# The first pair of heads scored in plain fp32 from k and q on both row halves

**Profiler page.** How to read it: one execution, slowest core, us unless ns; L and a number is a source line. 1 busy time by engine, 2 the same in 40 slices (tenths; PEclk the granted TensorE clock), 3 DMA queues, 4 the chain that set the end, 5 groups by cost and what they waited for, 6 DMA issues and landing times.

```text
span 999.3 us, 23051 instructions
## 1 busy us (share of the span) xinstructions
PE 984.2 (98%) x8952; PEld 816.4 (82%) x8952; DVE 570.4 (57%) x1171; ACT 464.6 (46%) x881; POOL 382.5 (38%) x298
## 2 busy tenths in 40 slices
PE   7999999999999998999999999999999999999998
PEld 7777777777777776689999999888888888888898
DVE  5788888888888877788584948554213112121121
ACT  4788888888888876854242513222112011111110
POOL 5777777777777786530000005285000000000000
PEclk9999999999999999999999999999999999999999
DMA  5644444444444433310000001142001001000010
GB/s 174 195 120 119 118 118 118 118 118 118 118 118 118 118 92 100 126 39 2 1 1 1 1 1 41 37 138 64 1 1 43 1 1 42 0 24 18 0 43 22
DMA packets 34476, 65.57 MB, mean 66 GB/s; under 512 B 6272, under 2 KB 15360, under 8 KB 34432
## 3 DMA queue, kind: packets, MB, share of 16 engines
q1 hardware_dynamic: 33984, 64.37, 22.6%
q10 hardware_dynamic: 448, 0.56, 0.2%
HBM read 42.93 MB, written 4.72 MB: 48 GB/s over the span
## 4 chain that ended last, share of the span: by engine, by line
PE 93%; DVE 1%; POOL 1%; issue 1%; DMA 1%; ACT 1%; SPq 1%; ACTq 0%; DVEq 0%; POOLq 0%
PE ps L833 18%; PE ps L835 18%; PE ps L834 18%; PE ps L779 15%; PE ps L767 12%; PE ps L710 8%; PE ps L750 1%; PE ps L751 1%; PE ps L752 1%; PE ps L885 1%; DMA k_over<-kl 1%; DVE prob L1339 1%; POOL prob L595 0%; PE ps L839 0%; DMA k_two<-in_k 0%
## 5 line engine op out<-in xcount | busy, mean ns | idle before, releaser
L595 POOL TENSOR_SCALAR prob<-prob,rsum 128x1152 f32<-128x1152 f32 x144 | 178.4, 1239 | 100.0 <-DVE rsum L1348 100.0
L1339 DVE TENSOR_SCALAR_CACHE_REDUCE prob<-ps 128x1152 f32<-128x1152 f32 x128 | 173.8, 1358 | 69.7 <-PE ps L767 62.1
L1112 ACT ACTIVATE prob<-prob,nmax 128x1152 f32<-128x1152 f32 x144 | 181.2, 1258 | 8.7 <-DVE prob L1339 3.4
L779 PE MATMUL ps<-pT,v_sb 128*64 128x288 f32 x1152 | 171.2, 420 | 0.0
L1584 DVE SCALAR_TENSOR_TENSOR f_l<-ps,f_h 128x512 fp32r<-128x512 f32 (+1 forms) x60 | 38.3, 638 | 222.4 <-ACT f_h L1284 222.4
L1284 ACT ACTIVATE f_h<-ps 128x512 fp32r<-128x512 f32 (+1 forms) x60 | 33.3, 555 | 254.8 <-PE ps L835 254.8
L1101 ACT ACTIVATE pT<-ps 128x512 f32<-128x512 f32 (+1 forms) x288 | 111.9, 435 | 68.9 <-PE ps L710 60.2
L767 PE MATMUL ps<-k_over,q_over 64*128 64x288 f32 x744 | 132.1, 310 | 1.3 <-DMA k_over<-kl 1.3
L767 PEld LDWEIGHTS ps<-k_over,q_over 64*128 64x128 f32 x744 | 102.7, 186 | 27.8 <-DVE prob L1339 25.8
L710 PE MATMUL ps<-ident,prob 64*128 64x64 f32 x2592 | 105.8, 223 | 4.0 <-POOL prob L595 3.0
L710 PEld LDWEIGHTS ps<-ident,prob 64*128 64x128 f32 x2592 | 101.2, 139 | 8.4 <-issue 8.4
(11 more groups left out here) (159 smaller groups left out, 2170.5 us busy)
## 6 DMA issues: line engine op xcount, KB each, us to landing
q_raw<-in_q SPq DMA_DIRECT2D x16, 640.0 KB, 5.0
k_raw<-in_k SPq DMA_DIRECT2D x16, 576.0 KB, 4.0
v_sb<-in_v SPq DMA_DIRECT2D x32, 288.0 KB, 2.9
k_over<-kh SPq DMA_DIRECT2D x31, 144.0 KB, 2.5
k_over<-kl SPq DMA_DIRECT2D x31, 144.0 KB, 2.6
out_x<-xT SPq DMA_DIRECT2D x4, 1024.0 KB, 4.1
q_over<-qh SPq DMA_DIRECT2D x31, 128.0 KB, 2.3
q_over<-ql SPq DMA_DIRECT2D x31, 128.0 KB, 2.3
```

Of the source, the lines that this page charges most:

```text
L595: g.tensor_scalar(sl, sl, rsum[:, s:s + 1], 0.0, ALU.mult, ALU.add).then_inc(norm_done, 1)
L779: ins = te.matmul(ps[PH * c:PH * c + PH, ACC_BANK, 0:n], v_sb[:, a, j, :], pT[:, a, j, c * n:c * n + n], start=(j == 0), stop=(j == KB - 1))
L1112: sc.activation(sl, sl, ACT.Exp, scale=-1.0, bias=nmax[:, s:s + 1], accum_out=esum[:, s:s + 1]).then_inc(exp_done, 1)
L1339: ve.tensor_scalar(prob[:, PROB_BUF[s], :].rearrange("p (c n) -> p c n", c=SCORE_BANKS), ps[:, b0:b0 + SCORE_BANKS, 0:CK], -SCALE, BIG, AL ...
```

**Old kernel.**

| | before |
|---|---|
| median of 3 runs | 999.11 us (998.91 to 1000.69) |
| profiled execution, its own time | 1001.16 us |
| its span | 999.3 us |
| TensorE busy | 984.2 us (98%) |
| mean granted clock | 0.996 |
| sum of q on both halves, VectorE | 4.11 us, for 0.43 us |
| first score product | 7.37 us |
| VectorE takes step 0 | 9.52 us |
| VectorE takes the tail, step 4 | 20.32 us |
| VectorE takes step 5 | 24.58 us |
| GpSimd subtracts kl of the second pair | 29.38 us, for 2.65 us |
| first score product of the second pair | 37.30 us |
| TensorE waits after 38 us until the attention is done | 3.9 us |

**Reference program.**

```python
def _attn_ref(q, k, v):            # 4 batches, 8 heads, seq 1152, head_dim 64, fp32
    B, H, S, D = q.shape
    factor = 2
    scale = 1.0 / np.sqrt(D)
    q_pool = q.reshape(B, H, S // factor, factor, D).mean(axis=3)
    scores = scale * np.matmul(q_pool, k.transpose(0, 1, 3, 2))
    scores = scores - np.max(scores, axis=-1, keepdims=True)
    attn = np.exp(scores)
    attn = attn / (np.sum(attn, axis=-1, keepdims=True) + 1e-09)
    return np.matmul(attn, v).astype(np.float32)

def reference(...):
    attn_out = _attn_ref(**attn_kwargs)
    x = attn_out.transpose(0, 2, 1, 3).reshape(B, S, H * D)
    x = _moe_ref(x=x, ...)         # gelu(x @ w_in), layer norm, w_sg over the sequence, gate, w_out
    return _moe2_ref(x=x, ...)     # token mixing w_tok1, w_tok2, channel mixing w_ch1, w_ch2
```

**Patch.** Both heads of the first pair are scored as plain fp32 products, from k and q loaded to both row halves: the tiles `k_two_b`, `q_two_b` and `q_tail` are new, lie in memory that the second pair's tiles use later or that is free at the start, and only q's two neighbours are added up. The first pair's split parts, its copies over to the other half and its own k_raw and q_raw loads are left out. Its tail is computed in two turns of four products, each with one head's 64 rows. The second pair's q and k are loaded right behind, and split and copied over in a different order. The warm-up loop on TensorE has four rounds instead of six, and the turns of the identity in step 4 are nine in all. The waits of the later pairs count from other numbers and order the same work.

```diff
+        ctx01 = ExitStack()
+        k_two_b = sb(ctx01, "k_two_b", [P, S])
+        sb(ctx01, "beside_k_two_b", [P, S])
+        q_two_b = sb(ctx01, "q_two_b", [P, 2, 4 * P])
+        sb(ctx01, "beside_q_two_b", [P, 2 * S - 8 * P + 2 * QC])
+        q_tail = sb(ctx01, "q_tail", [P, 2, P])
+        ctx01.close()
...
-        kh_two = sb(ctx0, "kh_two", [P, S], F32R)
-        kl_two = sb(ctx0, "kl_two", [P, S], F32R)
-        qh_two = sb(ctx0, "qh_two", [P, 4 * P], F32R)
-        ql_two = sb(ctx0, "ql_two", [P, 4 * P], F32R)
...
+        q_two_b_sum = prob[:, PROB_BUF[NS - 1], 0:4 * P]
+        q_tail_sum = prob[:, PROB_BUF[NS - 1], 4 * P:QC]
...
             eng.dma_start(q_two[rows, :, 2 * P:4 * P], q[0, 0:PH, :, 2 * P:4 * P]).then_inc(q_rest_in, 16)
+            eng.dma_start(q_tail[rows], q[0, rows, :, 4 * P:QC]).then_inc(q_tail_in, 16)
+            eng.dma_start(k_two_b[rows], k[0, PH:P, :]).then_inc(k_two_b_in, 16)
+            eng.dma_start(q_two_b[rows], q[0, PH:P, :, 0:4 * P]).then_inc(q_two_b_in, 16)
...
             load_two(sp, slice(PH, P))
-            load_q(0)
-            load_k(0)
-            sp.wait_ge(q_summed, 1)
             load_q(1)
-            sp.wait_ge(q_split, 1)
-            sp.wait_ge(k_split, 1)
-            put_over(1, 0)
             load_k(1)
             load_v(0, 0)
             load_v(0, 1)
...
             def body(i, par, first=False, last=False, more=True):
                 if not last and more:
-                    sp.wait_ge(q_summed, at(i, 1, 2))
+                    sp.wait_ge(q_summed, at(i, 1, 1))
                     load_q(i + 2)
                 if not first:
                     sp.wait_ge(acc_ready, at(i, 4, -2))
                     load_v(i, 0)
                 if not last:
-                    sp.wait_ge(s_ready, at(i, 2 * NS, 2 * TAIL_STEP))
-                    sp.nop(nofuse=True)
-                    sp.wait_ge(k_split, at(i, 1, 2))
-                    put_over(0, 1 - par)
+                    if first:
+                        sp.wait_ge(k_high, 1)
+                        put_k_over(0, 1, 0)
+                        sp.wait_ge(k_split, 1)
+                        put_k_over(0, 1, 1)
+                        sp.wait_ge(q_split, 1)
+                        put_q_over(0, 1)
+                    else:
+                        sp.wait_ge(s_ready, at(i, 2 * NS, 2 * TAIL_STEP))
+                        sp.nop(nofuse=True)
+                        sp.wait_ge(k_split, at(i, 1, 1))
+                        put_over(0, 1 - par)
                     if more:
                         load_k(i + 2)
-                    sp.wait_ge(s_ready, at(i, 2 * NS, 2 * NS))
+                    if not first:
+                        sp.wait_ge(s_ready, at(i, 2 * NS, 2 * NS))
                     put_over(1, 1 - par)
                 if not first:
                     sp.wait_ge(acc_ready, at(i, 4, 0))
@@ -556,14 +583,15 @@
             def sum_q(i):
-                pool.wait_ge(q_split, at(i, 1, 1))
-                pool.wait_ge(q_in, at(i, 16, 32))
...
                 pool.nop(nofuse=True)
                 g.tensor_tensor(q_sum[:, :], q_raw[:, 0, :], q_raw[:, 1, :], ALU.add).then_inc(q_summed, 1)
             def high_q(i, par):
-                pool.wait_ge(q_summed, at(i, 1, 2))
+                pool.wait_ge(q_summed, at(i, 1, 1))
                 if not (isinstance(i, int) and i == 0):
...
-                late = 4 if first else 0
+                sum_step, high_step, low_step, low_k_step = ((4, None, 7, 6) if first else
+                                                             (SUM_Q_STEP, HIGH_Q_STEP, LOW_Q_STEP, LOW_K_STEP))
                 for s in range(NS):
                     if not last:
...
+                        if s == sum_step:
                             sum_q(i)
-                        if s == HIGH_Q_STEP + late:
+                        if s == high_step:
                             high_q(i, 1 - par)
-                        if s == LOW_Q_STEP + late:
+                        if s == low_step:
                             low_q(i, 1 - par)
-                        if s == 3 and first:
-                            low_q(i - 1, par)
                         if s == HIGH_K_STEP and not first:
                             high_k(i, 1 - par)
-                        if s == (LOW_K_STEP + 3 if first else LOW_K_STEP):
+                        if s == low_k_step:
                             low_k(i, 1 - par)
...
+                    if s == 2 and first:
+                        pool.wait_ge(q_two_b_in, 32)
+                        g.tensor_tensor(q_two_b_sum, q_two_b[:, 0, :], q_two_b[:, 1, :], ALU.add).then_inc(q_two_b_summed, 1)
...
             rest = slice(2 * P, 4 * P)
             pool.wait_ge(q_rest_in, 32)
-            g.tensor_tensor(q_two_sum[:, rest], q_two[:, 0, rest], q_two[:, 1, rest], ALU.add).then_inc(q_rest_step, 1)
-            pool.wait_ge(q_rest_step, 1)
-            copy(qh_two[:, rest], q_two_sum[:, rest]).then_inc(q_rest_step, 1)
-            pool.wait_ge(q_rest_step, 2)
-            g.tensor_tensor(ql_two[:, rest], q_two_sum[:, rest], qh_two[:, rest].bitcast(F32), ALU.subtract).then_inc(q_rest_split, 1)
-            pool.wait_ge(q_in, 16)
-            g.tensor_tensor(q_sum[:, :], q_raw[:, 0, :], q_raw[:, 1, :], ALU.add).then_inc(q_summed, 1)
+            g.tensor_tensor(q_two_sum[:, rest], q_two[:, 0, rest], q_two[:, 1, rest], ALU.add).then_inc(q_rest_summed, 1)
+            pool.wait_ge(q_tail_in, 32)
+            g.tensor_tensor(q_tail_sum, q_tail[:, 0, :], q_tail[:, 1, :], ALU.add).then_inc(q_tail_summed, 1)
             body(0, 0, first=True)
...
-                if isinstance(i, int) and i + a == 0:
-                    cols = slice(c * CK, (c + 1) * CK)
-                    return (qh_two[half, q0:q0 + P], ql_two[half, q0:q0 + P], kh_two[half, cols], kl_two[half, cols])
                 if t == a:
...
-            def scores(i, par, s, first):
...
+            def first_scores(s):
+                if 2 <= s <= TAIL_STEP:
+                    pe.wait_ge(s_taken, s - 1)
+                elif s > TAIL_STEP:
+                    pe.wait_ge(s_taken, s)
+                if s == 0:
+                    pe.wait_ge(q_two_summed, 1)
+                if s == 2:
+                    pe.wait_ge(q_rest_summed, 1)
+                if s == TAIL_STEP:
+                    pe.wait_ge(q_tail_summed, 1)
+                    pe.wait_ge(k_two_b_in, 32)
+                    for turn in range(2):
+                        if turn:
+                            pe.wait_ge(tail_turn, 2)
+                        for c in range(0, SCORE_BANKS, 2):
+                            for t in range(2):
+                                half = slice(t * PH, t * PH + PH)
+                                bank = c + (t + turn) % 2
+                                ins = te.matmul(ps[:, bank, 0:CK], q_tail_sum[half], (k_two, k_two_b)[t][half, bank * CK:(bank + 1) * CK],
+                                                start=(turn == 0), stop=(turn == 1))
+                                if c:
+                                    ins.then_inc(s_ready if turn else tail_turn, 1)
+                    return
+                if s == TAIL_STEP + 1:
+                    pe.wait_ge(q_two_b_summed, 1)
+                q_of, k_of = ((q_two_sum, k_two), (q_two_b_sum, k_two_b))[head_of(s)]
+                q0, b0 = tile_of(s) * P, first_bank(s)
+                for m in range(2):
+                    if s == 0:
+                        pe.wait_ge(k_two_in[m], 32)
+                    for t in range(2):
+                        half = slice(t * PH, t * PH + PH)
+                        c = 2 * m + t
+                        ins = te.matmul(ps[:, b0 + c, 0:CK], q_of[half, q0:q0 + P], k_of[half, c * CK:(c + 1) * CK],
+                                        start=True, stop=True)
+                        if m == 1:
+                            ins.then_inc(s_ready, 1)
+            def scores(i, par, s):
...
-                    pe.wait_ge(over_put[1], at(i, 64, 64))
-                if first and s < LAG:
-                    if s >= 2:
-                        pe.wait_ge(s_taken, s - 1)
-                elif s != TAIL_STEP:
+                    pe.wait_ge(over_put[1], at(i, 64, 0))
+                if s != TAIL_STEP:
                     pe.wait_ge(s_taken, at(i, NS, s))
...
-            def step(i, par, s, first=False, tail=False):
-                if s in (0, TAIL_STEP) and not first:
+            def step(i, par, s, tail=False):
+                if s in (0, TAIL_STEP):
                     pe.wait_ge(v_in[s // TAIL_STEP], at(i, 16, 0))
                 if s >= LAG and not tail:
-                    if first and s == LAG:
-                        pe.wait_ge(s_taken, LAG - 1)
-                        turn_ident(0, 4 * KB)
-                        pe.wait_ge(s_taken, LAG)
                     transpose_p(i, s - LAG)
-                    if first and s == LAG:
```

(124 more changed lines are left out.)

**Estimate beforehand.** TensorE, with hardly any idle time from about 38 us on, was taken as the bound, so the gain is the earlier start of the second pair's scores: 37.3 - 32.3 = 5.0 us, giving 994.1 us, range 991.8 to 996.6 us.

**Effect.** New time over old: 0.9925, so faster.

| | before | after |
|---|---|---|
| median | 1000.69 us (998.91 to 1004.10, 5 runs) | 993.72 us (992.96 to 994.97, 5 runs) |
| ratio | | 0.9925, 95% interval 0.9906 to 0.9944 |
| profiled execution, its own time | 1001.16 us | 994.31 us |
| its span | 999.3 us | 992.5 us |
| VectorE takes step 0 | 9.52 us | 8.77 us |

What follows compares the result with a forecast made beforehand.

Steps and rivals of the forecast that it cites:

- The start of the second pair: Second pair's scores: copies land by about 29 us, TensorE's own order sets the start near 32.3 us, 5.0 us sooner.
- The tail: First pair's tail, in two turns: kl's 2.30 us subtraction leaves VectorE, so it is taken at 17.6 us instead of 20.32.
- Step 5 and the cycle: Step 5 follows at once, near 20.4 us instead of 24.58; the 2.64 us take-and-scores cycle grows by 0.2 us.
- The first step: First pair: plain fp32 needs only q's sum, ready at 4.54 us; first take near 8.2 us instead of 9.52, at low clock.
- the steady part keeps it: From about 38 us on, TensorE hardly idles and nothing there changes, so the 5.0 us lead is kept.
- The strongest way to the other side: Low clock of 8 to 12 us lasts through first pair, copies queue behind loads: about 1001.5 us; chance of slower 0.03.

**Why the prediction was right, and what it missed.**

The forecast was 994.1 us, 5.0 us sooner than the 999.11 us known then; 993.72 us were measured, 7.0 us under a median of before that had risen to 1000.69 us. The main cause is as forecast: the second pair of heads starts scoring sooner, 32.38 us against 37.30 us in the profiled executions and 30.83 against 35.61 us in a second profile of each, so 4.9 and 4.8 us (5.3 us in a profile of each with a later weight load issued early), and TensorE, which is busy almost without a gap from there, carries this lead to 380 us (4.84 us).

- **The start of the second pair.** Forecast near 32.3 us, set by TensorE's own order (last scores, turns, transposes, values) and no longer by the copies of the split k. Measured 32.38 us, with the values right in front of it in the chain. The margin was thinner than thought: the copies were forecast to be there by 29 us, but the last was only issued at 29 us, and with their order changed back they ended at 32.38 us and set the start, at 32.50 us. The kernel before without the first copies gained 2.24 us at step 5 (0.68 of it from quicker first steps), but only 0.67 us at the start of the second pair in its one profile, because the later copy, 4.84 us long there, held TensorE back by 2.9 us; its median fell by 3.0 us. By place, the lead was 0.75 us at step 0, 2.29 at the tail, 3.73 at step 5, 3.18 at step 8 and 4.92 at the start of the second pair. In the kernel before the wait for the first copies was worth 1.56 us between the tail and step 5 and the wait for the last one 1.32 us, 2.9 us together, so neither makes the 4.9 us. How they divide between plain fp32, the sooner splits and copies, and the fewer turns of the identity stays open: only the first copies were left out alone in the kernel before.
- **The tail.** Forecast to be taken at 17.6 us instead of 20.32, because the subtraction of kl leaves VectorE; measured 18.03 us. A subtraction of the same shape put back on VectorE (1.34 us) left the distance from the tail's first product to its take as it was, 4.62 against 4.64 us. In the changed kernel VectorE isn't what the tail waits for. In the kernel before the tail's first product, at 18.36 us, came 0.1 us behind the end of kl, but TensorE's own turns of the identity had ended only 0.28 us before it. So with all those turns kept, leaving out kl would have brought the tail 0.3 us at most; the changed kernel also leaves out all but nine of the 72 turns of that step, 54 of which stood ahead of the tail. Leaving out the nine as well brought the tail's take forward again, from 16.67 to 15.96 us. The forecast named only the subtraction; kl's own path in the kernel before goes on through the copies to step 5, which started at 23.36 us when the last of them had landed at 23.31.
- **Step 5 and the cycle.** Forecast near 20.4 us and 0.2 us longer per cycle; measured 20.85 us and 0.18 us (2.82 against 2.64 us). Between steps 5 and 8 the lead shrank from 3.73 to 3.18 us, 0.55 us for the 0.6 forecast. A step of plain fp32 scores was priced at 1.12 us and took 1.24 us. That step 5 came 0.45 us late and the second pair only 0.08 us is because the stretch between them, forecast as 11.9 us, took 11.5: two small errors that cancelled. The Trainium skill, FP8 and Floating Point Precision, section TensorE Precision Notes, says that true fp32 makes four passes through the array. The trace agrees: a plain product of 288 columns comes in two records 0.24 us apart, 0.48 us in all, and one of the split products in a single record of 0.13 us, close to a quarter.
- **The first step.** Forecast near 8.2 us with a low clock, as the granted clock had shown it in the kernel before; measured 8.77 us in one execution and 7.70 us in another of the same program. The products ran at half rate in the one (4.23 us for two steps) and at full rate in the other (2.21 us). The size was off by half a microsecond in either direction. The likely cause is the warm-up, cut from six to four rounds, but it isn't shown: all three profiled executions with six rounds in the changed kernel had quick first steps, and with four or three rounds two of six, few on either side. With six rounds the last transposes of the warm-up reach 272 ns; with four they take 421 ns to the end in the quick execution as in the slow one. The kernel before, with six rounds, has a quick and a slow start too: in one profile its clock fell to 0.62 and 0.52 from 8 to 12 us, in the other it stayed at 1.00 and all came 1.0 us sooner at the tail. In the total this isn't resolved: 992.32 us with six rounds, 994.33 us with four, intervals overlapping.
- **The step that failed: "the steady part keeps it".** The lead was kept until 380 us, but grew to 7.60 us by the end of the attention (from 4.68 to 6.89 us in the second profiles). GpSimd splits weights between the divisions of the last pairs. It waits for the third load of w_in, 4.0 us in the kernel before and 2.8 us in the changed one, and TensorE waits for the division behind it, 2.52 against 1.30 us; in the kernel before its clock also falls to half for a while behind that wait (0.50 in the window from 398 to 400 us). Issued one pair sooner, the load brought the kernel before from 1001.25 to 997.89 us and the changed kernel from 994.33 to 992.81 us. What is left between the two is 5.1 us, with a scatter of about 1.4, the forecast's 5.0. The sum had no term for this wait, although the table of the kernel before had 3.9 us of idle time of TensorE after 38 us; I read them as nearly nothing. In a second profile of before the wait was 2.20 us. Why the load takes longer to land there (5.7 against 4.5 us from issue, the median of the two loads issued together; 5.4 against 4.7 in the second profiles) stays open: the queue's order before it is the same in both kernels. It isn't fixed to the kernel before, since there, with the first pair's copies left out, it landed in 4.5 us too; but it was issued later and TensorE still waited 2.03 us.
- **The strongest way to the other side.** A low clock through the whole first pair was feared, with a start of the second pair after 37.3 us. Part of it exists: with three warm-up rounds one execution had half the clock from 20 to 26 us and started the second pair at 34.15 us. Even that is before 37.3 us. The 1001.5 us named for this way was not added up from anything.

That the total came within 0.4 us of the forecast is partly luck: the gain was 2 us larger than forecast, and the median of before, from which it was subtracted, 1.6 us higher.

**What to carry to other kernels.**

A change at the start of a kernel that is busy without gaps is worth the shift of the moment at which the busy part begins; but check every later wait of the bottleneck engine, since each is a place where a lead grows or shrinks. The 3.9 us of idle time that one calls nothing in a span of 1000 us hid something worth two thirds of the change to the kernel before (3.4 us for moving one load). A load that an in-order engine waits for belongs in the queue as soon as its buffer is free. Where several waits stand in a row, the next can take back what the first gives: leaving out the first copies brought 2.24 us at step 5 and 0.67 us at the second pair, in an execution slower than most, and 3.0 us in the median. And one profile is one execution: the same program started its second pair at 37.30 and at 35.61 us, so a lead is read from executions that start alike.

**What the runs showed of the hardware.**

- The same program, with its first 6.4 us alike to 0.01 us, had TensorE's first products once at full and once at half rate (0.24 and 0.49 us from one record of 288 columns to the next). In the half-rate stretch the granted clock of the windows read 1.00, the 2.4 GHz level, though the products took the time of the 1.2 GHz level. The windows showed other falls in the kernel before (0.62 from 8 to 10 us, 0.50 from 398 to 400 us) but not this start. The duration of like records was the better witness. The Trainium skill, TensorE: Matmul & The Clock Gate, section What's actually happening, says that the array is throttled until activity releases it and that the moment of the release differs from run to run; the two executions agree with it.
- A subtraction of 128x1152 on VectorE took 2.37 us in the kernel before and 1.34 us when put back into the changed kernel. In the kernel before a division of GpSimd beside it took 2.33 us, where others like it take 1.23 us; in the other run GpSimd's sum of 512 columns beside it took 2.02 us, against 1.26 us in the changed kernel, which has no such subtraction. The Trainium skill, GPSIMD Engine Reference, section 1. Specifications, says that GpSimd shares its SBUF interface with VectorE, with contention when VectorE's instruction has two SBUF inputs. The slower GpSimd work agrees with that. The put-back subtraction read one tile twice and also ran beside GpSimd, so why it was so much shorter isn't settled.
